# Moving low parts to Pool, a later gate, a shorter rare path and a split last tile in an attention and expert kernel

### What does this kernel compute?

```python
state = gamma * state + k[t] (x) v[t];  y[t] = scale * q[t] @ state
logits = x @ w_gate;  e = argmax(logits);  gate = softmax(logits)[e]
out = gate * (relu(x @ w1[e]) @ w2[e])            # rows over an expert's capacity give 0
h = out @ w_in
P = a0 + a1*h + a2*h**2 + a3*h**3
Q = 1 + |b0|*|h| + |b1|*h**2
result = (P / (Q + 1e-6)) @ w_out
```

### Which lines change?

Rows leave PSUM unscaled and ScalarE scales them in SBUF one tile later; VectorE's gate moves a tile back as well. The first weight load starts a tile earlier, and the second expert's weights are loaded only when its rows have been gathered. VectorE makes the last attention tile's low rows. The general path, unrolled before, is a loop over 16 windows. Pool makes all low parts of the output weight, two quarters of it (`OREADY = 2`) before the last stage. The last tile is made in two halves of 256 rows, and its sums end in turn.

```diff
+        def act_scale(t):
+            e = nc.scalar
+            e.wait_ge(s_x, t + 1)
+            e.wait_ge(s_gt, 2 * t + 2)
+            e.activation(xt[t % 2][:, :], xt[t % 2][:, :], ACT.Copy, scale=gate_all[:, t:t + 1]).then_inc(s_xs, 1)
...
         def dve_tile(t):
             if t >= 1:
                 dve_logits_apart(t - 1)
+            if t >= 2:
+                dve_gate(t - 2)
...
                 dve_choose(t - 1)
-                dve_gate(t - 1)
...
-                if 2 <= t < 2 + PIECES:
-                    sp_first_weights(0, 0, t - 2, PIECES)
+                if 1 <= t < 1 + PIECES:
+                    sp_first_weights(0, 0, t - 1, PIECES)
...
             store_x(NT - 1)
+            e.wait_ge(main.xd, 16 * NMAIN * 2)
             sp_weights(main, 0, 1, 0)
...
+        def act_general():
+            e = nc.scalar
+            with e.Fori(1, WINDOWS_ALL + 1) as i:
+                e.wait_ge(g_ld, i * 32)
...
-            spilled(e, flag[0], lambda: act_experts(general), redo)
+            spilled(e, flag[0], act_general, redo)
...
-        OREADY = 1
+        OREADY = 2
...
-        def dve_wout_ready(r, c):
-            e = nc.vector
+        def pool_wout_ready(r, c):
+            e = nc.gpsimd
             e.wait_ge(r.woH, c + 1)
             cols = slice(c * OQ, (c + 1) * OQ)
             e.tensor_tensor(woL[:, cols], w_out_raw[:, cols], woH[:, cols].bitcast(F32), ALU.subtract).then_inc(r.woL, 1)
...
-        def dve_wout_late(c, part):
-            e = nc.vector
+        def pool_wout_late(c, part):
+            e = nc.gpsimd
...
             act_hH(r, i, par, 2)
+            act_wout_ready(ready, 1)
             act_hH(r, i, par, 3)
...
-            if n in (3, 4):
-                dve_wout_late(1, n - 3)
-            elif n in (5, 6):
+            if n in (5, 6):
                 dve_win_late(2, n - 5)
-            elif n in (7, 8):
-                dve_wout_late(2, n - 7)
...
+        def pe_last_out():
...
+            for n in (LASTN - 2, LASTN - 1):
+                e.wait_ge(s_g, n + 1)
+                for s in range(TB // 2):
+                    step(n, s)
+            e.wait_ge(s_g, LASTN + 1)
+            for s in range(TB // 2):
+                step(LASTN, s).then_inc(s_m2, 1)
+            e.wait_ge(s_g, LASTN + 2)
+            for s in range(TB // 2, TB):
+                for n in (LASTN - 2, LASTN - 1):
+                    step(n, s)
+                step(LASTN, s).then_inc(s_m2, 1)
```

More of the change, by code:

```diff
@@ L207, in build_program @@
         s_st, s_se, s_sz = (sem(n) for n in ("s_st", "s_se", "s_sz"))
-        s_y, s_xT, s_xp, s_x = (sem(n) for n in ("s_y", "s_xT", "s_xp", "s_x"))
+        s_y, s_xT, s_xp, s_x, s_xs = (sem(n) for n in ("s_y", "s_xT", "s_xp", "s_x", "s_xs"))
+        s_xh, s_xd = sem("s_xh"), sem("s_xd")
         s_lg, s_lc, s_pick, s_hot, s_xl = (sem(n) for n in ("s_lg", "s_lc", "s_pick", "s_hot", "s_xl"))
@@ L450, in pe_x_late @@
             e = nc.tensor
-            e.wait_ge(s_xl, i + 1)
+            if i < LAST - 1:
+                e.wait_ge(s_xl, i + 1)
+            else:
+                e.wait_ge(s_xd, 1)
             e.wait_ge(s_fit, 2 * i + 2)
@@ L837, in dve_last_tiles @@
             dve_logits_apart(late)
+            dve_gate(late - 1)
             dve_choose(late)
@@ L876, in build_program, with __init__ @@
         class Run:
-            def __init__(self, tag, steps, windows, pieces=1):
-                self.steps, self.windows = steps, windows
-                self.late = (-16 if pieces > 1 else 0, 16 * (pieces - 1))
+            def __init__(self, tag, steps, pieces):
+                self.steps = steps
+                self.late = (-16, 16 * (pieces - 1))
                 self.ld = [[sem(f"{tag}_w{w}ld{p}") for p in range(2)] for w in (1, 2)]
@@ L924, in sp_weights @@
             wait(e, r.wL[w], (i * 2 + (par - 1)) * WC)
-            src = (w1, w2)[w].rearrange("e (t p) n -> p e t n", p=P)[:, bass.ds(r.expert(i, par), 1), :, :]
+            src = (w1, w2)[w].rearrange("e (t p) n -> p e t n", p=P)[:, bass.ds(i * 2 + par, 1), :, :]
             dst = raws[par][:, w, :].rearrange("p (o t n) -> p o t n", o=1, t=(KD, KF)[w])
@@ L959, in pool_low_rows, with dve_low_rows @@
             t = NT - LAST + i
-            e.wait_ge(s_x, rows_done(t, True))
+            e.wait_ge(s_xs, t + 1)
+            e.wait_ge(s_xh, i + 1)
             e.tensor_tensor(xtL[i][:, :], xt[t % 2][:, :], xtH[i][:, :].bitcast(F32), ALU.subtract).then_inc(s_xl, 1)
+        def dve_low_rows():
+            e = nc.vector
+            t = NT - 1
+            e.wait_ge(s_xh, LAST)
+            e.wait_ge(s_gt, 2 * t + 2)
+            e.scalar_tensor_tensor(out=xtL[LAST - 1][:, :], in0=rows_bank(t)[:, :], scalar=gate_all[:, t:t + 1],
+                                   in1=xtH[LAST - 1][:, :].bitcast(F32), op0=ALU.mult, op1=ALU.subtract).then_inc(s_xd, 1)
         def pool_x_stored():
@@ L1147, in dve_y @@
             b, lo = m // 2, m % 2
-            if isinstance(i, int) and i + par + m == 0 and r is main:
+            if isinstance(i, int) and i + par + m == 0:
                 e.wait_ge(s_clear, 1)
@@ L1177, in previous, with pe_experts @@
             return (i, 0) if par == 1 else (i - 1, 1)
-        def pe_experts(r, early=False, between=lambda: None):
+        def pe_experts(r, between):
             def step(i, par, more):
-                pe_up(r, i, par, early and isinstance(i, int) and i + par == 0)
+                pe_up(r, i, par, isinstance(i, int) and i + par == 0)
                 if more:
@@ L1186, in step, with act_experts @@
                     pe_down(r, i, par, False, between)
-            if not early:
-                pe_x(r, 0, 0)
             experts(nc.tensor, r, step)
[L1191 to L1195, removed]
+        def act_experts(r, last, next_to_last):
             def step(i, par, more):
-                if not more and last is not None:
+                if not more:
                     last(r, i, par)
@@ L1209, in step, with dve_experts @@
                     act_hH(r, i, par, c)
[L1210 to L1213, removed]
+                act_xH(r, *following(i, par))
+                for c in range(WC):
+                    act_split(r, *following(i, par), 0, c)
                 act_yt(r, i, par, 0, 2)
-                if not more:
[L1216 to L1226, removed]
+                if isinstance(i, int) and i * 2 + par == r.steps - 2:
+                    next_to_last()
+            experts(nc.scalar, r, step)
+        def dve_experts(r, last, behind_first):
+            def step(i, par, more):
+                if not more:
                     last(r, i, par)
@@ L1241, in step @@
                     dve_hL(r, i, par, c)
[L1242 to L1245, removed]
+                dve_xL(r, *following(i, par))
+                for c in range(WC):
+                    dve_split(r, *following(i, par), 0, c)
                 if isinstance(i, int) and i + par == 0:
@@ L1249, in step @@
                 dve_y(r, i, par, 0, 2, start)
[L1250 to L1257, removed]
             experts(nc.vector, r, step)
@@ L1263, in sp_pair, with sp_general @@
                     sp_weights(r, i, par, w)
-        main = Run("main", E, 1, PIECES)
-        general = Run("general", 2 * E, 2)
+        main = Run("main", E, PIECES)
+        g_ld, g_wH, g_wL, g_xd, g_xt, g_xH, g_xL = (sem(f"g_{n}") for n in ("ld", "wH", "wL", "xd", "xt", "xH", "xL"))
+        g_mm1, g_hH, g_hL, g_mm2, g_yl, g_ys, g_done = (sem(f"g_{n}") for n in ("mm1", "hH", "hL", "mm2", "yl", "ys", "done"))
+        WINDOWS_ALL = 2 * E
+        def sp_general():
+            e = nc.sync
+            with e.Fori(1, E + 1) as x:
+                for w in range(2):
+                    e.wait_ge(g_done, x * 2 + (w - 1))
+                    for m in range(2):
+                        src = (w1, w2)[m].rearrange("e (t p) n -> p e t n", p=P)[:, bass.ds(x - 1, 1), :, :]
+                        dst = raws[0][:, m, :].rearrange("p (o t n) -> p o t n", o=1, t=(KD, KF)[m])
+                        e.dma_start(dst, src).then_inc(g_ld, 16)
@@ new lines, in pool_general @@
+        def pool_general():
+            e = nc.gpsimd
+            for n in range(WINDOWS_ALL):
+                e.wait_ge(g_done, n + 1)
+                for s, rows in enumerate(ROWS):
+                    c = n * NMAIN + s
+                    e.indirect_dma_start(xd[0:rows, s, :], None, xbuf[:, :],
+                                         bass.IndirectOffsetOnAxis(ap=index[0:rows, c:c + 1], axis=0)).then_inc(g_xd, 16)
+        def act_general():
+            e = nc.scalar
+            with e.Fori(1, WINDOWS_ALL + 1) as i:
+                e.wait_ge(g_ld, i * 32)
+                for m in range(2):
+                    e.activation(WT[m][:, 0, :], raws[0][:, m, :], ACT.Copy).then_inc(g_wH, 1)
+                for s in range(NMAIN):
+                    e.wait_ge(g_xt, i * NMAIN + (s + 1 - NMAIN))
```

(204 more changed lines are left out.)

94 lines of the change are left out of this document (47 added, 47 removed).

### What does the profiler show before the change?

The page is one execution under the profiler, slowest core; times in us unless marked ns, Lnnn a source line. Parts: engine busy times, 40 slices in busy tenths (PEclk is TensorE's granted clock), DMA queues, the critical chain, the costliest instruction groups (busy, mean ns, idle before and its releaser), DMA issues.

```text
span 536.2 us, 8994 instructions
## 1 busy us (share of the span) xinstructions
PE 511.1 (95%) x3284; PEld 439.6 (82%) x3284; DVE 434.3 (81%) x822; ACT 323.3 (60%) x509; POOL 77.2 (14%) x94
## 2 busy tenths in 40 slices
PE   7989979899999999999979989999999999999994
PEld 6867859899999999998768868788888888888883
DVE  3678876986967868886499999998798988888783
ACT  2555655565755855775387777577666657565650
POOL 3533433266101101000000000003000002000002
PEclk9999998999999999999989999999999999999998
DMA  9999849947858467470400000001000000000001
GB/s 193 227 265 239 227 154 349 374 154 204 306 188 288 161 246 224 145 294 2 161 1 0 1 0 1 1 2 78 1 0 1 1 2 39 39 1 0 2 0 78
DMA packets 61007, 62.33 MB, mean 116 GB/s; under 512 B 41377, under 2 KB 41889, under 8 KB 60962
## 3 DMA queue, kind: packets, MB, share of 16 engines
q1 hardware_dynamic: 57346, 54.56, 33.2%
q0 software_dynamic: 2496, 6.84, 3.7%
q10 hardware_dynamic: 1120, 0.35, 0.3%
HBM read 55.43 MB, written 6.32 MB: 115 GB/s over the span
## 4 chain that ended last, share of the span: by engine, by line
PE 71%; DVE 15%; issue 5%; DMA 3%; ACT 2%; POOL 1%; SPq 1%; POOLq 0%; DVEq 0%; ACTq 0%
PE up_low L1032 6%; PE up_low L1031 6%; PE up_low L1033 6%; PE middle L1037 5%; PE up_high L1037 4%; PE up_low L1037 4%; PE yrows L1037 4%; PE yrows L1031 3%; PE yrows L1033 3%; PE yrows L1032 3%; PE up_high L1032 3%; PE up_high L1033 3%; PE up_high L1031 3%; PE middle L1038 2%; PE up_high L1038 2%
## 5 line engine op out<-in xcount | busy, mean ns | idle before, releaser
L944 DVE TENSOR_TENSOR T<-raw,T 128x1024 fp32r<-128x1024 f32 x60 | 71.5, 1221 | 21.8 <-ACT T L938 21.8
L938 ACT ACTIVATE T<-raw 128x1024 fp32r<-128x1024 f32 x60 | 60.4, 1067 | 27.9 <-PE yrows L1038 27.9
L1031 PE MATMUL up_low<-x2H,T 128*128 128x512 f32 x176 | 69.3, 394 | 3.9 <-DVE pa L1565 2.8
L1032 PE MATMUL up_low<-xsL,T 128*128 128x512 f32 x176 | 69.1, 393 | 0.0
L1033 PE MATMUL up_low<-x2H,T 128*128 128x512 f32 x176 | 68.5, 389 | 0.0
L1535 ACT ACTIVATE sq<-up_low 128x512 f32<-128x512 f32 x44 | 26.1, 593 | 60.4 <-PE up_low L1033 54.8
L1554 DVE SCALAR_TENSOR_TENSOR wa<-sq,coef,wa 128x512 f32<-128x512 f32 x48 | 35.9, 749 | 30.0 <-ACT wa L1537 30.0
L1619 POOL DMA_INDIRECT out_dram<-xs,rec x12 | 12.9, 1074 | 313.0 <-ACT xs L1607 310.3
L1547 ACT ACTIVATE rc<-wa,cst 128x512 f32<-128x512 f32 x48 | 34.8, 726 | 29.9 <-DVE wa L1554 27.5
L1031 PEld LDWEIGHTS up_low<-x2H,T 128*128 128x128 f32 x176 | 33.1, 188 | 13.0 <-issue 4.2
L1037 PE MATMUL middle<-hHL,T 128*128 128x448 f32 x128 | 41.9, 383 | 0.6 <-DVE hHL L1110 0.6
(11 more groups left out here) (214 smaller groups left out, 1307.3 us busy)
## 6 DMA issues: line engine op xcount, KB each, us to landing
raw<-in_moe_w_dram SPq DMA_DIRECT2D x14, 2048.0 KB, 10.0
raw<-in_moe_w_dram SPq DMA_DIRECT2D x8, 512.0 KB, 4.7
w_out_raw<-in_moe_w_out_dram SPq DMA_DIRECT2D x4, 1024.0 KB, 9.9
qin<-in_q_dram SPq DMA_DIRECT2D x12, 256.0 KB, 5.0
kin<-in_k_dram SPq DMA_DIRECT2D x12, 256.0 KB, 5.6
vin<-in_v_dram SPq DMA_DIRECT2D x12, 256.0 KB, 5.2
xbuf<-xt SPq DMA_DIRECT2D x12, 256.0 KB, 2.8
w_in_raw<-in_moe_w_in_dram SPq DMA_DIRECT2D x1, 2048.0 KB, 7.9
```

Source lines behind the costliest of these rows:

```text
L938: e.activation(WT[w][:, 0, cols], raws[par][:, w, cols], ACT.Copy).then_inc(r.wH[w], 1)
L944: e.tensor_tensor(WT[w][:, 1, cols], raws[par][:, w, cols], WT[w][:, 0, cols].bitcast(F32), ALU.subtract).then_inc(r.wL[w], 1)
L1031: nc.tensor.matmul(out_, aL, bH, start=start, stop=False)
L1032: nc.tensor.matmul(out_, aH, bL, start=False, stop=False)
```

### How long did it take before?

| what | value |
|---|---|
| median of three runs | 538.85 us (536.27 to 539.36) |
| profiled execution, its time and span | 538.02 us, 536.2 us |
| TensorE matmul busy | 511.1 us (95%) |
| VectorE, ScalarE, Pool busy | 434.3, 323.3, 77.2 us |
| VectorE's low part of the last expert's last group | starts at 247.40 us, 0.63 us |
| VectorE's late output-weight subtraction, 128x1024 | 1.22 us each, 6 of them |
| Pool's last four output stores, start | 527.77, 529.05, 530.33, 531.61 us |

### What happened to the run time?

Change in run time: +1.3%.

The changed kernel took 545.57 us, median of four runs (540.59 to 547.64), against 538.36 us for the kernel before on the same chip, also over four runs (over the 19 runs beside the experiments its median is 538.03). The ratio is 1.0131, with a 95% interval of 1.0068 to 1.0194: slower by about 1.3%. The profiled execution took 543.89 us, with a span of 542.1 us.

What follows compares the result with a forecast made beforehand. TensorE was taken to bound the kernel, busy 511 of 536 us, so only its gaps could be won. Gains of 8 us and losses of 7.7 us nearly cancel: no change, 537.5 us, between 530 and 545.

Steps and rivals of the forecast that it cites:

- won sum: Whole kernel: 3 us from the branch, 1.5 gathered rows, some 2.5 attention, about 1 staggered sums; 8 us together.
- lost sum: Last expert and last stage: about 3.7 us at the last low part, 3 from late halves, 1 first quarter; 7.7 us.
- the first quarter: Before the last stage: Pool's first early subtraction of the output weight's low parts costs about 1 us.
- the staggered sums: Last tile, made in two halves whose sums end in turn: about 1 us won.
- The forecast's way to a slower kernel: Last expert's TensorE pause adds 3.8 us, lower clock 2, ScalarE's jump stays as long: 544.5 us; chance of slower 0.23.
- Lost: the last expert: Pool's second ready quarter falls where TensorE awaits the last expert's low part: about 3.7 us, more with the clock.
- Lost: the last stage: Four late halves hold VectorE 10.2 us against 6.8 for its own subtractions: about 3 us lost, 2.8 of waits stay.
- Won: the branch: Start of last stage: shorter rare path shortens ScalarE's 5.29 us standstill; 3 us with lost clock, chances near three in four.
- Won: the attention: Attention, ahead of the experts: the earlier weight load and ungated rows win some 2.5 us.
- Won: the gathered rows: Second expert: gathering its rows before its weights load wins TensorE's 1.5 us wait.
- The rivals: Experiments' other causes: another part of the change, any work on Pool, or ScalarE's earlier copy; no chances given.

### Why was the prediction wrong?

**The main cause.** Pool's subtraction of the output weight's low parts held back VectorE's instructions with two SBUF inputs, and two of those stood on TensorE's path in the last expert: one took 3.65 us for 1.21, the other 3.48 for 0.63. With only this part undone the changed kernel fell from 545.57 to 536.11 us; with only this part made, the kernel before rose from 538.03 to 549.34 us. With Pool's two early subtractions replaced by fills of the same tiles, which take longer and read nothing, it took 537.18 us. So giving the low parts to Pool costs 9.5 to 11.3 us, and what Pool reads in the two early subtractions makes up 8.4 of them. In the three traces in which Pool reads there, 27.6 to 28.9 us lie between TensorE's first matmuls of the last expert's second group and the last stage; in the three others 19.2 to 19.8 do.

**The forecast** was a won sum of 8 us against a lost sum of 7.7 us, no change, 537.5 us with a range up to 545. (The two sums alone give 538.6 us from the 538.85 before; the last microsecond has no term.) The time came out at 545.57, slower. The mechanism of the loss and its place were right; both sums were off, the won one more. The steps that failed: in the lost sum nothing stood for the slower clock behind TensorE's pause in the last expert (2.5 us), and the first quarter stood at 1 us (2.0); in the won sum nothing was charged for holding back the second expert's weights (the 1.5 us saved cost 2.0 elsewhere), and the staggered sums stood as a gain of 1 us (a loss of 0.5).

The forecast's way to a slower kernel, 544.5 us, came near the result in part by luck: its pause (3.8 us) and its clock (2 us) did come, at 3.0 and 2.5, but it also had the jump of ScalarE behind the branch stay as long, which it did not, and it left the 2.0 us of the first quarter out.

**Lost: the last expert (forecast 3.7 us, "more with the clock", and 1 us for the first quarter).** Pool was forecast to hold up the last low part that TensorE waits for, and, less, a weight split before it. Measured 8.4 us, from TensorE's first matmuls of the last expert's second group (`up_high`) to the first matmul of the last stage. Pool's first quarter stretched a weight split from 1.2 to 3.65 us, and TensorE waited 2.0 us for it. The second quarter stretched the last low part from 0.63 to 3.48 us, and TensorE's wait grew from 0.6 to 3.54 us. Behind it the granted clock fell to the lower level: from 251.90 to 257.32 us nine pairs of matmuls took 5.4 us where 0.32 us a pair makes 2.9, another 2.5 us. These are 7.4 of the 8.4 us; the last 1.0 was not followed up. The forecast named the clock and gave it no number in its sum; that term, and a first quarter at half its size, are what was missing, while the pause itself (3.0 us) was smaller than its 3.7.

**Lost: the last stage (forecast 3 us).** Measured 1.9 us between the first product with the output weight and the end of the first block, and 2.0 against the changed kernel with the low parts back on VectorE (92.84 to 90.80 us); the kernel before ran 3.3 us of that stretch at the lower clock, and these two did not. Right in kind: TensorE's waits for VectorE there grew. The working was off on both sides: the forecast had Pool's four late halves hold VectorE for 10.2 us and VectorE's own subtractions take 6.8, where six of 1.22 are 7.3. In the trace four of VectorE's instructions grew, two from 0.74 to 2.88 us and two from 0.68 to 2.20, 7.3 us in all. So VectorE comes out even, and what TensorE loses is that the hold comes in a few long pieces: a wait of 1.5 us stands behind one of them (not tried by itself).

**Won: the branch (forecast 3 us, lost clock included).** Right: 3.5 us between the first matmul of the last stage and the first product with the output weight. ScalarE stood still 5.29 us behind the long rare path, and started the last stage 8.5 us after TensorE; with the short loop it starts 4.9 us after TensorE and its wait there ends with TensorE. The lower clock behind TensorE's wait for the first low part (a granted clock of 0.50 from 273.5 to 276.8 us) has gone as well. With only Pool's part in the kernel before, which keeps the long path, that wait is 3.9 us. The Trainium skill, Runtime: NRT & Kernel Launch, section Instruction fetch mechanics, says that a taken branch out of the prefetched pages stalls for a fetch; the vanished 5.29 us agree, though no run changed the path's length alone, and no trace shows the fetch.

**Won: the attention (forecast 2.5 us).** The earlier weight load and the ungated rows were to save time ahead of the experts. Nearly right: the first expert starts 2.0 us earlier.

**Won: the gathered rows (forecast 1.5 us).** TensorE's wait of 1.5 us for the second expert's rows has gone, but the step that failed is that nothing was charged for loading the second expert's weights only after those rows. ScalarE waited 5.51 us for the second matrix, and TensorE 2.0 us behind that:

```profile
108.62 1.06 ACT L945 ACTIVATE T<-raw 128x1024 fp32r<-128x1024 f32 x1 [5.51 <-DMA raw<-in_moe_w_dram]
```

With the hold on the weights alone taken out, this wait of 2.0 us went and the one of 1.5 did not come back, in the one run made (543.93 us); so it is not shown that the hold is what saved the 1.5. With the low parts back on VectorE the wait behind the hold was 2.4 us, and the granted clock behind it 0.91 in an 18 us stretch that had 1.00 before and in the changed kernel. Of the 2.9 us that this run was ahead at the first expert 0.3 were left at the last one, and the last stage started at 257.24 us, no earlier than the 257.07 before.

**Won: the staggered sums (forecast 1 us).** The last tile, made in two halves, was to end sooner. Wrong in sign: from the end of the first block to the end of the span the two kernels with a whole last tile (the one before, and that with Pool's part alone) take 173.2 us, the four with the split one 173.7. TensorE waits 0.90 and 0.76 us in the split tile for VectorE's halves; no run changed the split alone.

**The sum again, from the traces:** 2.0 (attention), less 0.6 (the 1.5 of the rows against the 2.0 of the weights, as the lead, down from 2.0 us at the first expert to 1.4 at the last, shows it), 3.5 (branch) and less 0.5 (end) make 4.4 us won; 8.4 and 1.9 make 10.3 us lost. The difference, 5.9 us, is that of the two spans, by construction, since the terms are the steps between six points of the two traces. The medians lie 7.2 us apart; the other 1.3 us are not in the traced pair.

**The rivals.** The rest of the change costs nothing to speak of (0.9987 of the time before, interval 0.9959 to 1.0015). ScalarE's copy of the second quarter costs about 0.2 us. Pool's work as such costs nothing when it only writes. The Trainium skill, SBUF — State Buffer, section Who interferes with whom, says that a VectorE instruction with two SBUF inputs contends with a Pool instruction that reads SBUF and not with one that only writes. These runs agree: 3.48 us beside the subtraction, 0.62 us beside the fill, and 0.62 us for a sum with one operand in PSUM beside the subtraction.

**Left open.** The changed kernel's four runs spread over 7 us where 19 runs of the kernel before spread over 3.2; the longer ones have the lower granted clock (0.991 at 540.59 us, 0.986 at 543.89, 0.983 at 547.25 and 547.64), and what sets it apart from run to run was not tried.

### What carries over to other kernels?

Before a subtraction with two SBUF inputs goes from VectorE to Pool to unload VectorE, ask which of VectorE's two-input instructions run beside it: each can be held until the Pool instruction ends, and a 128x2048 subtraction was 4.6 us here. Look for the one that TensorE waits for, and price the slower clock behind a new wait of TensorE as its own term. Count what each saved wait moves elsewhere: a load held back so that a gather can land early is itself awaited later.

### What did the hardware show that was not expected?

The hold goes both ways: Pool's 128x1024 subtraction took 2.82 us at best and 4.01 us at worst, where it was released while VectorE was in the middle of two-input instructions (that VectorE's hold made the difference is read from the timeline and was not tried by itself). And the wait of 3.5 us in the last expert, 11 us after one of 2.0 us, was followed by about 5.5 us at a granted clock of half speed, which added 2.5 us to its price. The price is not fixed, though: with the hold on the second expert's weights taken out, the same two waits stood there, the clock was low behind the first one already (0.66 from 240 to 245 us, where it had been 1.00) and still high right behind the second (0.95 from 250 to 255 us, where it had been 0.59), and the last stage started at the same 264.0 us.
